# GpSimd's two-input operations in pieces, masks made earlier, and ReLU and squaring of layer 1 exchanged between two engines

## The edit

Four things. GpSimd's subtractions for the low parts go in pieces: four for a weight tile, one for each pair of heads of the keys, two for the queries. The masks of kind 1 are made ahead of the first unit, those of kinds 2 and 3 behind units 3 and 4 (before: kinds 1, 2 and 3 behind units 2, 6 and 7). In layer 1 of the banded path VectorE takes the ReLU from PSUM into `sq`, and ScalarE squares `sq` in place and then writes the high part as before. The semaphores keep their meaning: `h_read` now comes from VectorE and `act1_ready` from ScalarE. Layer 2 and the path for wide windows are as they were.

```diff
--- before.py
+++ after.py
@@ -459,9 +459,14 @@
                                    ALU.mult, ALU.add).then_inc(w_high, 1)
 
             def weight_low(i):
+
                 pool.wait_ge(w_high, i + 1)
-                pool.tensor_tensor(weights[:, i, LO, :, :], weights_raw[i][:, LO, :],
-                                   weights[:, i, HI, :, :].bitcast(F32), ALU.subtract).then_inc(w_ready, 1)
+                for n in range(4):
+                    c, cols = n // 2, slice(n % 2 * DM // 2, (n % 2 + 1) * DM // 2)
+                    raw = weights_raw[i][:, LO, c * DM + n % 2 * DM // 2:c * DM + (n % 2 + 1) * DM // 2]
+                    ins = pool.tensor_tensor(weights[:, i, LO, c, cols], raw, weights[:, i, HI, c, cols].bitcast(F32),
+                                             ALU.subtract)
+                ins.then_inc(w_ready, 1)
 
             def split_k(heads, cols, done):
 
@@ -469,8 +474,11 @@
                                    ).then_inc(bk_high, 1)
                 splits[0] += 1
                 pool.wait_ge(bk_high, splits[0])
-                pool.tensor_tensor(bkT[D:P, heads, cols], bk_raw[D:P, heads, cols],
-                                   bkT[D:P, heads, cols].bitcast(F32), ALU.subtract).then_inc(done, 1)
+                for h in range(heads.start, heads.stop, 2):
+                    two = slice(h, h + 2)
+                    ins = pool.tensor_tensor(bkT[D:P, two, cols], bk_raw[D:P, two, cols],
+                                             bkT[D:P, two, cols].bitcast(F32), ALU.subtract)
+                ins.then_inc(done, 1)
 
             def split_kq(k):
 
@@ -485,8 +493,11 @@
                 lows[0] += 1
                 pool.wait_ge(bq_high, k - EARLY + 1)
                 pool.wait_ge(bk_low, lows[0])
-                pool.tensor_tensor(bq_lo[:, r, :], q_raw3[:, k % 3, :], bq_hi[:, r, :].bitcast(F32),
-                                   ALU.subtract).then_inc(kq_ready, 1)
+                for n in range(2):
+                    at = slice(2 * P * n, 2 * P * (n + 1))
+                    ins = pool.tensor_tensor(bq_lo[:, r, at], q_raw3[:, k % 3, at], bq_hi[:, r, at].bitcast(F32),
+                                             ALU.subtract)
+                ins.then_inc(kq_ready, 1)
 
             def split_earlier(k):
 
@@ -634,6 +645,10 @@
             nc.scalar.activation(abs_b[:, :], coef_b, ACT.Abs).then_inc(coef_ready, 1)
 
             def banded():
+                def square(blk, i):
+                    act.wait_ge(h_read, blk * FT + i + 1 + CREDIT)
+                    nc.scalar.activation(sq[:, i % 2, :], sq[:, i % 2, :], ACT.Square).then_inc(act1_ready, 1)
+
                 def weight_high(i):
                     act.wait_ge(w_loaded[i], 16)
                     nc.scalar.activation(weights[:, i, HI, :, :].rearrange("p c n -> p (c n)"),
@@ -683,7 +698,7 @@
                     slot(s)
                     for qt in turned_at(s):
                         tile_out(qt)
-                relu(0, 0)
+                square(0, 0)
                 hidden(0, 0)
 
                 for blk in range(BLOCKS):
@@ -694,7 +709,7 @@
                             for s, qt in events(blk, i, 0):
                                 event(s, qt)
                         if nxt:
-                            relu(*nxt)
+                            square(*nxt)
                             hidden(*nxt)
                         else:
                             from_first_h()
@@ -884,6 +899,9 @@
                                                ).then_inc(act2_ready, 1)
 
             def banded():
+                def relu(blk, i):
+                    dve.wait_ge(mm1_done, blk * FT + i + 1 + CREDIT)
+                    nc.vector.tensor_scalar(sq[:, i % 2, :], h_ps[:, 0:NT], 0.0, None, ALU.max).then_inc(h_read, 1)
 
                 def bias(kind, first, last, of):
                     return nc.vector.tensor_scalar(band_bias[:, kind, first:last], of, MASKED / SCALE,
@@ -976,13 +994,14 @@
 
                 links[0] = common_links
                 masks(0)
+                masks(1)
                 for s in range(LEAD):
                     slot(s)
                     for qt in turned_at(s):
                         tile_out(qt)
-                    if s in (2, 6, 7):
-                        masks((2, 6, 7).index(s) + 1)
-                square(0, 0)
+                    if s in (3, 4):
+                        masks(s - 1)
+                relu(0, 0)
                 hidden(0, 0)
 
                 for blk in range(BLOCKS):
@@ -993,7 +1012,7 @@
                             for s, qt in events(blk, i, 0):
                                 event(s, qt)
                         if nxt:
-                            square(*nxt)
+                            relu(*nxt)
                             hidden(*nxt)
                         if more:
                             for s, qt in events(blk, i, 1):
```

## The computation

```python
scores = q @ k.T / sqrt(64)             # 2 batches, 8 heads, 768 positions
keep = is_sink | ((rel >= 0) & (rel < window))   # n_sink 4, window 128
a = softmax(where(keep, scores, -1e9))
x = (a @ v) as (1536, 512)
h = maximum(x @ w_in, 0)                # layer 1
x = h * h @ w_out
h = x @ w_in2                           # layer 2
g = (a0 + a1*h + a2*h**2 + a3*h**3) / (1 + |b0|*|h| + |b1|*h**2 + 1e-6)
out = g @ w_out2
```

## Where the time went without the edit

| | |
|---|---|
| median of 3 runs | 670.52 us (670.09 to 674.56) |
| the profiled execution's own time | 672.72 us |
| its span | 670.9 us |
| TensorE matmul busy | 654.5 us (98%) |
| VectorE busy | 447.9 us (67%) |
| ScalarE busy | 377.7 us (56%) |
| GpSimd busy | 330.9 us (49%) |
| granted TensorE clock | 1.000 |

### Its profile

One profiled execution on the slowest core, in us unless ns is written; L12 is line 12 of the kernel. 1 busy time (PEld: TensorE's weight loads), 2 busy tenths in 40 slices (PEclk: granted clock), 3 DMA queues, 4 the chain that ended last, 5 costly groups with the idle time before them and its releaser, 6 DMA issues.

```text
span 670.9 us, 10181 instructions
## 1 busy us (share of the span) xinstructions
PE 654.5 (98%) x3714; PEld 617.3 (92%) x3714; DVE 447.9 (67%) x665; ACT 377.7 (56%) x804; POOL 330.9 (49%) x316
## 2 busy tenths in 40 slices
PE   7999999999999999999999998999999999999997
PEld 6889998999999999999999997889899999999995
DVE  6656564444344344343466679999899989998995
ACT  3755555334444354443322256677877787778874
POOL 3968573313242212300022337777777767776773
PEclk9999999999999999999999999999999999999999
DMA  7743241203311113100043430002100210001001
GB/s 248 258 146 119 97 162 40 64 1 121 93 40 40 40 40 134 40 9 1 20 125 124 127 110 0 1 1 95 48 1 0 95 48 0 1 1 48 1 0 53
DMA packets 28971, 43.49 MB, mean 65 GB/s; under 512 B 4080, under 2 KB 19440, under 8 KB 28400
## 3 DMA queue, kind: packets, MB, share of 16 engines
q1 hardware_dynamic: 28912, 42.74, 19.6%
HBM read 36.44 MB, written 6.29 MB: 64 GB/s over the span
## 4 chain that ended last, share of the span: by engine, by line
PE 77%; DVE 14%; ACT 3%; issue 3%; POOL 2%; DMA 1%; DVEq 0%; SPq 0%; ACTq 0%; POOLq 0%
PE h_ps L1146 22%; PE y_ps L1158 18%; PE y_ps L1384 15%; PE s_ps L1146 7%; PE o_ps L1233 4%; PE o_ps L1146 3%; DVE s_ps L879 3%; PE s_ps L1216 2%; PE s_ps L1200 2%; DVE o_ps L879 2%; DVE sq L842 2%; DVE p_buf L882 1%; DVE p_buf L873 1%; DVE h_ps L879 1%; DMA y_scratch<-xT 1%
## 5 line engine op out<-in xcount | busy, mean ns | idle before, releaser
L1146 PE MATMUL h_ps<-xT,weights 128*128 128x384 f32 x960 | 190.2, 340 | 0.7 <-ACT sq L594 0.7
L1146 PEld LDWEIGHTS h_ps<-xT,weights 128*128 128x128 f32 x960 | 167.4, 188 | 2.5 <-issue 1.0
L1158 PE MATMUL y_ps<-hid,weights 128*128 128x384 f32 x768 | 156.7, 344 | 0.0
L1384 PE MATMUL y_ps<-weights,hid 128*128 128x512 f32 x576 | 144.3, 395 | 2.3 <-POOL hid L561 1.0
L1158 PEld LDWEIGHTS y_ps<-hid,weights 128*128 128x128 f32 x768 | 134.5, 188 | 0.7 <-issue 0.2
L1384 PEld LDWEIGHTS y_ps<-weights,hid 128*128 128x128 f32 x576 | 107.2, 188 | 24.3 <-POOL hid L561 2.4
L656 ACT ACTIVATE bprobs<-bnegs,neg_max 128x288 f32<-128x288 f32 (+2 forms) x96 | 72.0, 759 | 67.2 <-DVE neg_max L925 66.8
L842 DVE TENSOR_TENSOR sq<-sq 128x384 f32<-128x384 f32 x64 | 45.4, 710 | 88.9 <-ACT sq L594 88.8
L561 POOL TENSOR_TENSOR hid<-p_buf,hid 128x384 fp32r<-128x384 f32 x63 | 64.8, 1028 | 40.0 <-ACT hid L762 39.6
L552 POOL TENSOR_TENSOR q_buf<-h_abs,q_buf 128x384 f32<-128x384 f32 x64 | 64.8, 1013 | 34.5 <-ACT q_buf L617 32.0
L879 DVE RECIPROCAL s_ps<-q_buf 128x384 f32<-128x384 f32 x31 | 79.4, 2561 | 3.2
(11 more groups left out here) (102 smaller groups left out, 940.4 us busy)
## 6 DMA issues: line engine op xcount, KB each, us to landing
weights_raw<-in_w_pack SPq DMA_DIRECT2D x32, 512.0 KB, 4.6
bk_raw<-in_k_pack SPq DMA_DIRECT2D x24, 256.0 KB, 3.3
q_raw<-in_q_pack SPq DMA_DIRECT2D x24, 256.0 KB, 3.4
bv<-in_v_pack SPq DMA_DIRECT2D x24, 128.0 KB, 2.0
y_scratch<-xT SPq DMA_DIRECT2D x2, 1536.0 KB, 6.1
xT<-y_scratch SPq DMA_DIRECT2D x2, 1536.0 KB, 7.2
out_y<-out_stage SPq DMA_DIRECT2D x3, 768.0 KB, 3.5
out_y<-out_stage SPq DMA_DIRECT2D x3, 256.0 KB, 2.9
```

Of the source, the lines that this page charges most:

```text
L1146: ins = nc.tensor.matmul(bank, weights[:, i, wp, W_IN, t * P:(t + 1) * P], x, start=(t == 0 and n == 0), stop=(t == KC - 1 and n == 2))
L1158: ins = nc.tensor.matmul(y_ps[:, m, 0:NT], weights[:, i, wp, W_OUT, m * P:(m + 1) * P], hid[:, i % 2, gp, :], start=(i == 0 and n == 0), s ...
L1384: ins = nc.tensor.matmul(y_bank(turn, t), hid2[:, i % RING, gp, t * P:(t + 1) * P], weights[:, i, wp, W_OUT, :], start=(i == 0 and n == 0) ...
```

## A guess before measuring

TensorE was taken to set the time wherever kept fed, with gaps only before about 150 us. From 670.5 us, masks -2.0, layer 1 -2.2 and pieces +0.3 gave about 666.6; predicted 666.8 us, between 664.3 and 669.8.

## Measured

The kernel now needs 0.88% less time.

The changed kernel takes 666.38 us (median of 6 runs, 665.79 to 668.29). The kernel before, run three more times beside it, has a median of 673.25 us over all 6 runs (670.09 to 674.56), above the 670.52 us of its first three. The medians lie 6.9 us apart; the means, 672.57 and 666.68 us, have the ratio 0.9912, 95% interval 0.9885 to 0.9940: a gain of 0.9%, about 5.9 us. The profiled execution has a span of 666.5 us and took 668.29 us itself, the slowest of the six.

The account below looks back on a forecast made before the run.

Parts of the forecast that it names:

- Where the time could come from: Whole kernel: TensorE has gaps only before about 150 us and is busy 169.95 of 170 us from 200 to 370.
- The size in layer 1: From 45 to 150 us: half to two thirds of TensorE's 3.9 us idle time given back, about 2.2 us.
- The cost of the pieces: GpSimd's subtractions: some 0.15 us per split, mostly off the path, costing perhaps 0.3 us.
- The exchange: Layer 1: squaring leaves the shared path (about 0.52 us on ScalarE) and one hand-over goes; part of the 2.2 us.
- The masks: First 20 us: made ahead of the weights, they save about 1.4 and 0.7 us, nearly 2 us.
- Slower by a table load: Rival, beside the attention: Square needs another table, 1.28 us per load, up to 120 us; unlikely, slower by over 1%: 0.03.
- The sum: Whole kernel: 670.5 - 2.0 - 2.2 + 0.3, about 666.6 us; predicted 666.8 us.

## Afterwards

### Why the forecast time held, and which of its terms did not

**The main cause.** The gain is GpSimd's subtractions going in pieces, so that VectorE waits for a piece and not for a whole operation. With the pieces alone the kernel took 0.9927 of the time before (0.9899 to 0.9954), and with pieces and masks 0.9918 (0.9902 to 0.9934), against 0.9912 (0.9885 to 0.9940) for everything, so most of the gain of 5.9 us is there without ReLU and squaring changing places. With masks and exchange but whole subtractions it took 1.0002 (0.9981 to 1.0022). The longest squaring on VectorE fell from 2398 to 1136 ns with pieces and to 843 ns with the subtractions cut to 8 columns (which leaves out most of the low parts), while its median stayed at 559 ns. With the subtractions cut, and ReLU, squaring and masks left as they were, the first block of layer 1 came to 95.78 us, the same as the whole change (95.90), from 100.83.

The Trainium skill, "SBUF — State Buffer", section "Who interferes with whom", says that a VectorE instruction with two SBUF inputs, or in a two-port mode, and a GpSimd instruction that reads SBUF can't share: whichever starts first holds the port pair for the whole instruction. The traces agree, in both directions: a low part that began 0.14 us behind GpSimd's subtraction took 1.57 us instead of 0.56, and where the low part began first, GpSimd's operation was the longer one (1.47 against 1.29 us). VectorE's ReLU, with its one input in PSUM, never exceeded 559 ns in 64 executions.

**Where the time could come from: right.** The prediction allowed gains only ahead of 150 us, since TensorE was busy for 169.95 of 170 us afterwards. The last block of layer 1 took 67.92 us before and after, and the gains of the profiled execution lay ahead of layer 1 (35.94 to 32.98 us) and in its first block (100.83 to 95.90). The first of these is loose: the same code ahead of layer 1 took 36.31 us in the kernel without the exchange.

**The size in layer 1: too small.** The prediction took half to two thirds of TensorE's 3.9 us of idle time, 2.2 us. The first block gained 4.9 us, more than all that idle time. The step that failed was to read the loss from TensorE's busy time, which is modelled: in the first block it showed 3.8 us idle where the weight loader showed 6.7. The loader's idle time there fell by 5.0 us, as much as the block gained, and that of the matmuls by 3.1.

**The cost of the pieces: about right and off the path.** The prediction took 0.15 us per split and 0.3 us on the path. A weight tile in four pieces holds GpSimd for 2.89 us on average instead of 2.43, about 0.15 us per split. No wait of TensorE for GpSimd's low parts appeared.

**The exchange: wrong.** The prediction counted on a saved hand-over and on the squaring leaving the shared path. With GpSimd's subtractions cut to 8 columns the chain from the start of the ReLU to the end of the low part takes 2.26 us exchanged and 2.23 us unexchanged (medians of 64 steps). A hand-over between engines took only 0.03 to 0.04 us and ScalarE takes 0.03 us between two operations of its own, so nothing was saved, and VectorE's ReLU is slower (0.56 against 0.49 us). With the subtractions cut, the exchange changed the first block by 0.08 us. Beside pieces and earlier masks it took 0.7 us off the first block in one pair of profiled executions, and the ratio stayed the same (0.9912 against 0.9918). Alone, with whole subtractions, it gained 3.5 us in the first block, and the kernel got no faster that could be measured (0.9985, 0.9954 to 1.0015). The low part now met key subtractions that it had been ahead of before. That goes with a loss of 0.8 and 0.9 us in block 2 in two profiled executions, and of 0.9 us in block 1 in one of them; with the subtractions cut, block 2 lost nothing. In the whole change, whose subtractions go in pieces, the losses were 0.15 and 0.3 us.

**The masks: the mechanism only in part.** The prediction blamed GpSimd's two-input operations for masks that stretch, and took 2 us for making them earlier. GpSimd's one-input operation of 1.04 us holds VectorE up as well: two mask operations took 1.23 us beside it, with hardly any two-input work left. Made earlier, the masks still met it in two of three profiled executions (1.29 and 1.22 us) and missed it in the third (0.44 and 0.37 us); it went by when the first weight tile arrived. With masks and exchange but whole subtractions, the stretch ahead of layer 1 took 35.77 us, against 35.94 before. No run had the earlier masks alone. The ratios with and without the masks, 0.9918 and 0.9927, lie within each other's intervals, so what the masks are worth stays open.

**Slower by a table load: did not happen.** The prediction's rival had ScalarE load another function table for each squaring. The profile has one table load, as before, ScalarE's squaring took 512 to 528 ns in all 64 steps, and the kernel got faster.

**The sum.** 666.8 us was forecast and 666.38 measured, and that so small a distance came out is in part luck: two errors cancel. The forecast stood on 670.5 us and a gain of 3.9 (by its own sum, 666.6); the kernel before came to 673.25 us when more runs were taken, and the gain was about 5.9. In the two profiles 7.9 us were gained in the two early stretches and 3.5 given back: 0.85 us by a later start, 1.8 us in the last store, the rest in blocks 1 and 2 and layer 2.

### What to carry to other kernels

When a VectorE operation on SBUF takes two or three times its median, look for the GpSimd operation that ends when it does. Cutting that operation into pieces bounds the wait at one piece, for about 0.15 us a split on an engine that has time. One-input operations that are left whole still hold VectorE up: beside them low parts of the changed kernel took up to 1.41 us instead of 0.56. Moving work between engines to avoid the wait shifts the phase of what stays behind, and the remaining operation can run into the next long one, so count the operations that stay exposed and where they will start. Judge TensorE's starvation by the weight loader's idle time as well as by its modelled busy time.

### What the runs showed of the hardware

- GpSimd's one-input fp32 operation over 128x1024 holds up VectorE as its two-input ones do: a low part that started 0.07 us behind it took 1.38 us instead of 0.56, and two masks of 32 and 256 columns took 1.23 us instead of 0.37.
- The same 1.5 MB store of a block's result took 6.1 to 6.4 us in six profiled executions and 7.5 or 7.6 in two. It was slow with the exchange alone, and with exchange and cut subtractions, and usual in the other six, among them the whole change and exchange with masks. Behind the wait of 1.85 or 1.90 us that it caused, the granted clock fell to 0.70 and 0.66 over five microseconds, a mix of the levels of 1.2 and 2.4 GHz, and the block lost 2.7 to 3 us in all. A wait of 1.69 us at 19 us in the kernel with pieces and masks went ahead of a granted clock of 0.87 from 20 to 30 us in the same way. Whether the exchange has a part in the slow store was not settled: in the profiled executions it never came without the exchange, and twice it did not come with it. Over all executions the mean granted clock was below 0.999 in all seven with exchange and cut subtractions and in 3 of 6 with the cut alone, but also in 16 of 39 of the kernel before, so a lowered clock needs no exchange.
- Layer 2 took 268.28 to 268.32 us in five of the eight profiled executions and 268.65 or 268.66 in the other three, and the end behind the last copies 7.50 us in one and 5.57 to 5.78 in the rest. The three with the longer layer 2 are the three kernels with the masks made earlier; what links the two, no run shows. Steps of this kind, and the spread of the kernel before from 669.77 to 680.48 us over all its runs, set how small a difference can be told.
